# Attention's weighted sum: plain float32 on two column halves of TensorE in place of split products

## What was changed

The split of the values and of the transposed probabilities goes. Each transposed bank is copied once, as plain float32, into `probs_t`: the first of a tile's three by ACT, the other two by DVE. `probs_t` and `v_raw` have two buffers, for even and odd pairs. The product of head 0 goes to PSUM partitions 0 to 63 and that of head 1 to 64 to 127, with 64-column weights straight from `v_raw`, head by head in turn. One copy of 128 partitions by ACT takes the result to `x_t`. The weighted sum of a pair now lies wholly in the nine slots of the pair after it, two key tiles at a time. The loop over the pairs is written out.

```diff
-            v_raw = sb("v_raw", [P, 2, KT, D])
+            v_raw = sb("v_raw", [P, 2, 2, KT, D])
-            v_split = sb("v_split", [P, 2, KT, 2, D], f32r)
-            probs_hi = sb("probs_hi", [P, KT, 2 * SQ], f32r)
-            probs_lo = sb("probs_lo", [P, KT, 2 * SQ], f32r)
-            o_parts = sb("o_parts", [P, 2, NV])
+            probs_t = sb("probs_t", [P, 2, KT, 2 * SQ])
...
-            PV_AT = {5: (0, 0, 0, 0, 3), 6: (0, 0, 0, 3, 6), 7: (0, 0, 0, 6, KT),
-                     8: (0, 0, 1, 0, 5), 0: (1, 0, 1, 5, KT), 1: (1, 1, 0, 0, 5), 2: (1, 1, 0, 5, KT),
-                     3: (1, 1, 1, 0, 5), 4: (1, 1, 1, 5, KT)}
+            PV_AT = {0: (0, 0, 2), 1: (0, 2, 4), 2: (0, 4, 6), 3: (0, 6, KT),
+                     4: (1, 0, 2), 5: (1, 2, 4), 6: (1, 4, 6), 7: (1, 6, 8), 8: (1, 8, KT)}
...
-                with engine.Fori(1, PAIRS - 1) as p:
+                for p in range(-1, PAIRS + 1):
                     for i in range(QT):
                         slot(p, i)
...
-                    tasks = {0: [(k_high, 1, 0), (sum_q, 1)], 1: [(k_low, 1, 0)], 2: [(v_high, 0, 0), (v_low, 0, 0)],
-                             3: [(q_high, 1)], 4: [(q_low, 1)], 5: [(v_high, 0, 1)],
-                             6: [(k_high, 1, 1)], 7: [(k_low, 1, 1)], 8: [(v_low, 0, 1)]}
+                    tasks = {0: [(k_high, 0), (sum_q,)], 1: [(k_low, 0)], 3: [(q_high,)], 4: [(q_low,)],
+                             6: [(k_high, 1)], 7: [(k_low, 1)]}
...
-                def weighted(p, hd, half, begin, end):
+                def weighted(p, half, begin, end):
...
                     for kt in range(begin, end):
-                        for w, moving in enumerate((probs_hi, probs_lo)):
-                            last = nc.tensor.matmul(o_ps[:, 0:NV],
-                                                    v_split[:, hd, kt, :, :].rearrange("p a d -> p (a d)"),
-                                                    moving[:, kt, cols],
-                                                    start=(kt == 0 and w == 0), stop=(kt == KT - 1 and w == 1))
+                        for hd in range(2):
+                            cols = slice(hd * SQ + half * NV, hd * SQ + (half + 1) * NV)
+                            last = nc.tensor.matmul(o_ps[hd * HALF:(hd + 1) * HALF, 0:NV],
+                                                    v_raw[:, p % 2, hd, kt, :], probs_t[:, p % 2, kt, cols],
+                                                    start=(kt == 0), stop=(kt == KT - 1))
...
-                    nc.scalar.activation(probs_hi[:, 3 * r:3 * r + 3, tile * P:(tile + 1) * P],
-                                         ring_ps[:, at % RB, 0:3 * P].rearrange("p (c q) -> p c q", c=3),
-                                         ACT.Copy).then_inc(probs_hi_made, 1)
+                    nc.scalar.activation(turned_tile(pair, n), turned_bank(at), ACT.Copy).then_inc(probs_t_act, 1)
...
-                    nc.scalar.activation(o_parts[own, 0, :], o_ps[own, 0:NV], ACT.Copy)
-                    nc.scalar.activation(o_parts[own, 1, :], o_ps[other, 0:NV], ACT.Copy)\
-                        .then_inc(o_copied, 1)
+                    nc.scalar.activation(x_flat[:, p * SQ + half * NV:p * SQ + (half + 1) * NV], o_ps[:, 0:NV],
+                                         ACT.Copy).then_inc(o_copied, 1)
...
-                def probs_low(pair, n, at):
...
-                def add_parts(p, hd, half):
...
+                def turned_copy(pair, n, at):
+
+                    probs_t_free(dve, pair, n)
+                    dve.wait_ge(probs_turned, pair * TPR + n + 1)
+                    nc.vector.tensor_copy(turned_tile(pair, n), turned_bank(at)).then_inc(probs_t_dve, 1)
```

More of the change, by code:

```diff
@@ L155, in attention_moe_kernel @@
             k_split_made = sem("k_split_made")
-            v_hi_made = sem("v_hi_made")
-            v_split_made = sem("v_split_made")
             q_sum_made = sem("q_sum_made")
@@ L171, in attention_moe_kernel, with exists @@
             probs_turned = sem("probs_turned")
-            probs_hi_made = sem("probs_hi_made")
-            probs_lo_made = sem("probs_lo_made")
+            probs_t_act = sem("probs_t_act")
+            probs_t_dve = sem("probs_t_dve")
             o_made = sem("o_made")
             o_copied = sem("o_copied")
-            o_added = sem("o_added")
             PREP_AT = {0: (0, 1, "k0 k1"), 1: (0, 1, "k2 q0"), 2: (0, 1, "q1 q2"),
                        5: (1, 0, "k0 k1"), 6: (1, 0, "k2 q0"), 7: (1, 0, "q1 q2")}
-            PV_AT = {5: (0, 0, 0, 0, 3), 6: (0, 0, 0, 3, 6), 7: (0, 0, 0, 6, KT),
-                     8: (0, 0, 1, 0, 5), 0: (1, 0, 1, 5, KT), 1: (1, 1, 0, 0, 5), 2: (1, 1, 0, 5, KT),
-                     3: (1, 1, 1, 0, 5), 4: (1, 1, 1, 5, KT)}
[L188 to L198, removed]
+            PV_AT = {0: (0, 0, 2), 1: (0, 2, 4), 2: (0, 4, 6), 3: (0, 6, KT),
+                     4: (1, 0, 2), 5: (1, 2, 4), 6: (1, 4, 6), 7: (1, 6, 8), 8: (1, 8, KT)}
+            PV_TILE = [6, QT - 1]
+            def exists(p):
+                return 0 <= p < PAIRS
             def slot_rounds(p, i):
@@ L213, in attention_moe_kernel, with wait_ring @@
             ROUNDS = ROUND_AT[QT - 1] + len(slot_rounds(0, QT - 1))
-            TAKEN = {"p": (probs_lo_made, TPR), "k": (k_ready, 2 * PREP), "q": (q_ready, 2 * PREP)}
-            def wait_ring(engine, p, at):
+            def wait_ring(p, at):
                 bank = at % RB
@@ L222, in wait_ring @@
                         p, at = p - 1, ROUNDS - 1 - (ROUNDS - 1 - bank) % RB
-                    if isinstance(p, int) and p < -1:
+                    if p < -1:
                         return
@@ L226, in wait_ring, with phases, probs_t_free, turned_tile @@
                     what, pair, n = slot_rounds(p, slot)[at - ROUND_AT[slot]]
[L227 to L237, removed]
-                with engine.Fori(1, PAIRS - 1) as p:
+                    if not exists(pair):
+                        continue
+                    if what == "k":
+                        nc.tensor.wait_ge(k_ready, 2 * PREP * pair + n + 1)
+                    elif what == "q":
+                        nc.tensor.wait_ge(q_ready, 2 * PREP * pair + n + 1)
+                    elif n % PR == 0:
+                        nc.tensor.wait_ge(probs_t_act, pair * QT + n // PR + 1)
+                    else:
+                        nc.tensor.wait_ge(probs_t_dve, (pair * QT + n // PR) * (PR - 1) + n % PR)
+                    return
+            def phases(slot):
+                for p in range(-1, PAIRS + 1):
                     for i in range(QT):
                         slot(p, i)
[L241 to L244, removed]
+            def probs_t_free(engine, pair, n):
+                if n // PR == 0:
+                    at_least(engine, o_made, 2 * (pair - 1))
+            def turned_tile(pair, n):
+                tile, r = n // PR, n % PR
+                return probs_t[:, pair % 2, 3 * r:3 * r + 3, tile * P:(tile + 1) * P]
+            def turned_bank(at):
+                return ring_ps[:, at % RB, 0:3 * P].rearrange("p (c q) -> p c q", c=3)
             block = mem.enter_context(nc.Block())
@@ L256, in load_v @@
                 def load_v(p, hd):
-                    at_least(sp, v_split_made, 2 * p - 2 + hd + 1)
-                    sp.dma_start(v_raw[:, hd, :, :].rearrange("p t d -> p (t d)"),
-                                 v_view[2 * p + hd, :, :]).then_inc(v_loaded[hd], 16)
+                    at_least(sp, o_made, 2 * (p - 1))
+                    sp.dma_start(v_raw[:, p % 2, hd, :, :].rearrange("p t d -> p (t d)"),
+                                 v_view[2 * p + hd, :, :]).then_inc(v_loaded[p % 2], 16)
                 def load_q(p):
@@ L270, in _ @@
                 load_k(0, 1)
-                def load_pair(p):
-                    if exists(p + 1, "k"):
+                for p in range(PAIRS):
+                    load_v(p, 0)
+                    load_v(p, 1)
+                    if exists(p + 1):
                         load_k(p + 1, 0)
-                    load_v(p, 0)
-                    if exists(p + 1, "q"):
                         load_q(p + 1)
                         load_k(p + 1, 1)
[L279 to L284, removed]
                 for n in range(2):
@@ L291, in _ @@
             def _(pool):
[L292 to L297, removed]
+                nc.gpsimd.memset(ident[:, :], 0.0).then_inc(ident_made, 1)
+                pool.wait_ge(ident_made, 1)
+                nc.gpsimd.affine_select(out=ident[:, :], in_=ident[:, :], compare_op=ALU.not_equal, fill=1.0,
+                                        base=0, pattern=[[-1, P]], channel_multiplier=1)\
+                    .then_inc(ident_made, 1)
                 pool.wait_ge(ident_made, 2)
@@ L323, in k_low @@
                         .then_inc(k_split_made, 1)
[L325 to L336, removed]
                 def sum_q(p):
@@ L362, in slot @@
                     pair, tile = (p, i - 1) if i else (p - 1, QT - 1)
```

(110 more changed lines are left out.)

## What the kernel has to compute

```python
B, H, S, D = 4, 8, 1152, 64
q_pool = q.reshape(B, H, S // 2, 2, D).mean(axis=3)      # 576 queries a head
scores = matmul(q_pool, k.transpose(0, 1, 3, 2)) / sqrt(D)
attn = exp(scores - max(scores, axis=-1, keepdims=True))
attn = attn / (sum(attn, axis=-1, keepdims=True) + 1e-09)
x = matmul(attn, v)                                      # the weighted sum
x = x.transpose(0, 2, 1, 3).reshape(B * 576, H * D)      # 2304 x 512
h = x @ w_in;   x = (h * cos(h)) @ w_out                 # 512 -> 2048 -> 512
h = x @ w_in2;  out = elu(h) @ w_out2
```

## Baseline

| | |
|---|---|
| time, median of 3 runs | 1400.66 us (1399.81 to 1401.44) |
| span of the profiled execution | 1397.9 us |
| granted TensorE clock, mean | 0.995 of full speed |
| busy PE | 1345.6 us, 96% |
| busy PEld (weight loads) | 1275.7 us, 91% |
| busy DVE | 964.2 us, 69% |
| busy ACT | 806.3 us, 58% |
| busy POOL | 583.7 us, 42% |

### One profiled run, no edit

How to read it: one execution, slowest core, us unless ns; L and a number is a source line. 1 busy time by engine, 2 the same in 40 slices (tenths; PEclk the granted TensorE clock), 3 DMA queues, 4 the chain that set the end, 5 groups by cost and what they waited for, 6 DMA issues and landing times.

```text
span 1397.9 us, 26075 instructions
## 1 busy us (share of the span) xinstructions
PE 1345.6 (96%) x8336; PEld 1275.7 (91%) x8336; DVE 964.2 (69%) x2004; ACT 806.3 (58%) x1665; POOL 583.7 (42%) x594
## 2 busy tenths in 40 slices
PE   6999999999999998799999999999999999999998
PEld 5999999999999997789999999998899999999997
DVE  5888888888888886798676777789534343433433
ACT  6989999899998896555343444455423232222322
POOL 5777777777777763672111111157311111111110
PEclk9999999999999999999999999999999999999999
DMA  3111111112111110330000000033000000000000
GB/s 119 52 51 51 51 51 53 57 51 58 52 51 51 51 47 1 106 98 23 1 0 0 0 0 0 0 91 109 28 1 23 1 23 0 23 0 23 0 23 23
DMA packets 52329, 50.34 MB, mean 36 GB/s; under 512 B 2880, under 2 KB 37696, under 8 KB 52288
## 3 DMA queue, kind: packets, MB, share of 16 engines
q1 hardware_dynamic: 52288, 49.82, 12.6%
HBM read 45.09 MB, written 4.72 MB: 36 GB/s over the span
## 4 chain that ended last, share of the span: by engine, by line
PE 49%; DVE 8%; POOL 1%; issue 1%; ACT 0%; POOLq 0%; DVEq 0%
PE y_ps L843 25%; PE h_ps L820 25%; DVE act_out L1011 3%; DVE act_out L1018 2%; POOL arg L793 1%; DVE act_out L1004 1%; DVE arg L993 1%; DVE act_out L1026 1%; ACT w_in_hi L955 0%; DVE x_lo L986 0%; POOL w_out_lo L778 0%; ACT L914 0%; DVE g_lo L1036 0%; POOL w_in_lo L778 0%; DVE stage L886 0%
## 5 line engine op out<-in xcount | busy, mean ns | idle before, releaser
L820 PE MATMUL h_ps<-x_hi,w_in_hi 128*128 128x384 f32 x768 | 259.1, 337 | 5.0 <-DVE x_lo L986 5.0
L820 PE MATMUL h_ps<-x_hi,w_in_lo 128*128 128x384 f32 x768 | 258.9, 337 | 0.0
L820 PE MATMUL h_ps<-x_lo,w_in_hi 128*128 128x384 f32 x768 | 258.4, 337 | 0.0
L367 POOL TENSOR_SCALAR probs<-probs,exp_inv 128x1152 f32<-128x1152 f32 x144 | 178.1, 1237 | 159.9 <-DVE exp_inv L561 159.9
L928 ACT ACTIVATE g_hi<-act_out 128x384 fp32r<-128x384 f32 x192 | 100.8, 525 | 245.4 <-DVE act_out L1026 204.8
L569 DVE TENSOR_SCALAR_CACHE_REDUCE probs<-score_ps 128x1152 f32<-128x1152 f32 x144 | 195.5, 1358 | 61.0 <-PE score_ps L398 57.8
L578 DVE TENSOR_TENSOR probs_lo<-ring_ps,probs_hi 128x384 fp32r<-128x384 f32 x432 | 223.3, 549 | 13.5 <-ACT probs_hi L479 10.7
L998 DVE TENSOR_SCALAR arg<-h_ps 128x384 f32<-128x384 f32 x96 | 53.5, 558 | 235.8 <-PE h_ps L820 235.8
L479 ACT ACTIVATE probs_hi<-ring_ps 128x384 fp32r<-128x384 f32 x432 | 192.2, 501 | 34.6 <-PE ring_ps L412 31.9
L412 PE MATMUL ring_ps<-ident,probs 128*128 128x128 f32 x1296 | 189.0, 280 | 13.5 <-POOL probs L367 10.1
L398 PE MATMUL score_ps<-k_t,q_t 128*128 128x384 f32 x960 | 193.2, 339 | 2.6 <-DVE probs L569 1.9
(11 more groups left out here) (69 smaller groups left out, 2747.1 us busy)
## 6 DMA issues: line engine op xcount, KB each, us to landing
k_raw<-in_k_dram SPq DMA_DIRECT2D x32, 288.0 KB, 2.8
q_raw<-in_q_dram SPq DMA_DIRECT2D x16, 576.0 KB, 4.4
v_raw<-in_v_dram SPq DMA_DIRECT2D x32, 288.0 KB, 2.8
stage<-in_moe_w_in_dram SPq DMA_DIRECT2D x32, 256.0 KB, 3.0
stage<-in_moe_w_out_dram SPq DMA_DIRECT2D x32, 256.0 KB, 2.6
out_dram<-stage SPq DMA_DIRECT2D x12, 192.0 KB, 2.1
out_dram<-stage SPq DMA_DIRECT2D x12, 128.0 KB, 2.3
out_dram<-stage SPq DMA_DIRECT2D x12, 64.0 KB, 1.8
```

The costliest lines, as they stand in the source:

```text
L367: nc.gpsimd.tensor_scalar(probs[:, r, :], probs[:, r, :], exp_inv[:, r:r + 1], 1.0, ALU.mult, ALU.mult).then_inc(probs_made, 1)
L820: last = nc.tensor.matmul(h_ps[:, j % HR, 0:TB], w_in[w][:, c, j * P:(j + 1) * P], x_split[x][:, c, :], start=(i == 0), stop=(i == len(ste ...
```

## Timing with the edit

Run time went up by 2.5%.

The changed kernel takes 1435.61 us (median of 4 runs, 1433.8 to 1437.5) against 1400.89 us of the kernel before: a ratio of 1.0247, 95% interval 1.0232 to 1.0261. It is slower by 35 us.

A forecast was written before the change was run, and what follows sets the result against it. The prediction took TensorE to bound the attention half, where the change acts. It summed 1400.7 - 12 (products) + 13 (array switches) - 8 (waits) to about 1393 us, range 1370 to 1520, stretched upward for the rival.

The forecast's parts named there:

- TensorE sets the pace in the attention: Attention half: TensorE's instructions follow without a gap inside a slot; its waits come to only 8.0 us of 460.
- A plain product makes four passes, and the halves run side by side: 0.48 us a key tile: Weighted sum: four passes of 0.12 us per plain float32 product, both heads at once, against 0.52 us a key tile before.
- The forecast saving of 12 us: Weighted-sum products: 0.04 us less per key tile, 288 times.
- The switch costs 0.09 us more at each place, 13 us in all: Both ends of 144 attention slots: switching between full and half array may cost about 0.09 us more each time.
- the sign of the forecast: Whole kernel: faster, about 1393 us from 1400.7; chances 0.5 faster by over 0.2%, 0.4 slower by over 0.2%.
- Most of the 8 us of waiting for POOL's probabilities goes: Attention: TensorE's 8 us of waiting is on the path and mostly goes as POOL loses v_split; counted as 8 us saved.
- The rival: the halves do not overlap, 1525 us: Weighted sum: each product takes 0.48 us alone, 17.3 us a pair against 9.4; no separate chance, slower overall 0.4.

## Review

### Why the prediction was wrong

The main cause of the 35 us: each time TensorE goes from full-width work to products on half of its columns and back, it loses about 0.365 us more than at the same place before the change, and it does so in nine slots of each of 16 pairs, about 50 us in all. That is more than the cheaper products save. Shown by two controls: with plain float32 products at full width (one product for a key tile, one head left out) the place takes 0.99 us beside the streaming of the products, against 0.97 us before the change and 1.33 us on halves, so that 0.34 of the 0.365 us goes with the width; half-width products with one head left out cost what both cost, 1432.9 us for the kernel against 1435.6. What the engine does in that time is not shown.

Point by point:

- *TensorE sets the pace in the attention.* Right. It stayed the limit, and the 77 to 140 us of work taken off each of the other engines did not make the kernel faster.
- *A plain product makes four passes, and the halves run side by side: 0.48 us a key tile.* Right: 0.484 us measured, with one head or with two. The forecast saving of 12 us is 16 us by the measured slopes (9.7 to 8.7 us a pair, 16 pairs). The Trainium skill, "FP8 and Floating Point Precision", section "TensorE Precision Notes", also gives four passes to true float32. The trace does not count passes, but the time agrees: two instructions a product, 0.243 us apart at the granted clock of 1.0 (2.4 GHz), make four times the 0.12 us that the forecast took for one pass of 288 columns.
- *The switch costs 0.09 us more at each place, 13 us in all.* This is the step that failed: the term was mis-sized. The 0.09 us was read from the first product after a transpose, in a kernel that never leaves full width; and though the text names both ends of a slot, the sum charges it once. On halves the first product starts 0.17 us later than before, the scores begin another 0.09 us later, and they spread by 0.11 us: 0.365 us, four times the term, and with it the sign of the forecast: with the measured terms for products and places its own sum, 1400.7 - 16 + 50 - 8, gives about 1427 us. Only the sum can be put down to the width: at full width, too, plain float32 spreads the scores, but they begin earlier by more. The scores' first weight load, which used to start under the last product, now comes after 0.44 us in which no load runs, at each place. The Trainium skill, "TensorEngine Tiling (Array Packing)", section "Key Properties", says that a change of tiling mode drains the engine. The trace agrees as far as it goes: on the way back the scores' first load starts 0.34 us after the last product starts, where before the change the two started together; the page gives no size.
- *Most of the 8 us of waiting for POOL's probabilities goes.* Wrong as it stood. The changed kernel requests the next pair's keys and queries behind the values, whose loads wait until the weighted sum of two pairs ago is done; POOL waited up to 2.8 us for queries, and TensorE's waits grew by 5 us between 100 and 560 us, and from 10.1 to 20.7 us over the attention. With keys and queries requested first and nothing else altered, the kernel took 1425.2 us, 10.4 us less. Even then the waits fall below those before the change only in the middle (5.6 us against 8.0 us between 100 and 560 us); over the attention they are 12.3 us against 10.1, so no gain from the lighter POOL is shown.
- *The rival: the halves do not overlap, 1525 us.* It did not happen. The kernel is slower for another reason, which the forecast had priced too low.

The sum by measured terms: 16 us saved in the products, 50 us lost at the places (together the distances between starts from the last transpose through the products and the scores grew by 34.9 us), about 10 us lost to late loads, some 7 us gained between other matmuls (6.4 us of it from scores straight to transposes): 37 us, against 37.7 us between the two profiled executions. With the loads reordered 24 us of the loss remain, and the places with their products account for more than all of it: they take 32.9 us more than before the change, in the starts of the matmuls, and at full width in that order the kernel took 1391.5 us.

Gathering the half-width products into four slots of a pair instead of nine lowered the sum of the distances from the last transpose through the products to the scores by 28 us, but the kernel took 1470.0 us: in short slots TensorE now waited longer for the other engines (38.0 us for probabilities between 100 and 560 us, against 13.2 us). So the price of the places cannot simply be saved by having fewer of them; whether a more even grouping would pay was not tried. Nor was half width with the old rounded split products tried, so how much a switch costs between other types than plain float32 stays open.

### What to carry to other kernels

Price a switch of TensorE's array width for itself, in and out, and count how often the schedule makes it: here 0.365 us against 1.0 us of useful products at each visit ate all that the products saved. Products on two column halves do overlap fully; but by these numbers they save 1.0 us a pair, so that three visits a pair already cost more than they save (an estimate, 3 x 0.365 us; the kernel makes nine, and no run has fewer than four). When a buffer is added and its load gets a new wait, look at what stands behind that load in the same queue.

### What the runs showed of the hardware that was not expected

- A plain float32 product of 128 by 288 appears as two instructions, 0.243 us apart; a second one on the other column half adds nothing (0.484 us a key tile with one such product or two).
- Going to half width and back: the first half-width product starts 0.20 us after the last full-width transpose (0.03 us at full width before the change, 0.11 us for plain float32 at full width), and on the way back the weight loads stand idle for 0.44 us ("issue") ahead of the scores at each place, against 0.0 us before the change.
- Plain float32 ahead of the rounded scores spaces out the first two of them at either width (0.28 us on halves, 0.39 us at full width, 0.17 us before the change).
